# A third score buffer in the last head, the router batch by batch, and halved tiles at its end

## The diff under test

In the last head the score steps go round three pairs of banks instead of two, and the logits of batch 0 (without its tail) are computed there, half of them after step 3 and half after step 6. The tails are turned batch by batch, right after the four tiles of their batch, and the copies of rows are dealt out anew between ScalarE and VectorE. The `from_x` loads wait after each batch. The slot sums of the last batch stand ahead of the fold product, and the last addition to `s_all` and the turn of the first layer's rows are done in halves.

```diff
...
@@ -201,6 +201,8 @@
             return 6 if j % 2 == 0 else 4
         def step_bank(n, s):
+            if n == HEADS - 1:
+                return (2, 0, 6)[s % 3]
...
@@ -366,10 +371,8 @@
                     sp.wait_ge(sums_done, HEADS)
                 load_piece(PRE + i)
             for i in range(FROM_X):
-                if i == 0:
-                    sp.wait_ge(xn_full, tail_tile(0) + 1)
-                elif i == 4:
-                    sp.wait_ge(xn_full, tail_tile(1) + 1)
+                if i in (0, 2, 4, 6):
+                    sp.wait_ge(xn_full, QT * (i // 2 + 1))
                 load_piece(PRE + STAGED + i)
             sp.wait_ge(s_full, B)
...
@@ -579,7 +582,9 @@
                         pe.wait_ge(turn_free, 2 * min(n + 2, HEADS))
                 if n == 0 and s == 1:
                     pe.wait_ge(turn_free, 4)
-                if NT * n + s >= 2:
+                if n == HEADS - 1 and s >= 2:
+                    pe.wait_ge(exp_done, NT * n + max(s - 2, 0))
+                elif NT * n + s >= 2:
                     pe.wait_ge(exp_done, NT * n + s - 1)
                 b0 = step_bank(n, s)
...
@@ -635,6 +640,28 @@
                                            src[:, HALF * h:HALF * h + HALF], start=first, stop=not first)
                 mm.then_inc(sums_done, 1)
+            def logits(b, tiles=range(KD)):
+                if b < B - 1:
+                    pe.wait_ge(x_done, 2 * PAIRS * (b + 1))
+                else:
+                    pe.wait_ge(x_done, HEADS - 2)
+                    pe.wait_ge(x_last, 2)
+                    pe.wait_ge(e_done, b - 1)
+                    pe.wait_ge(l_saved, b - 1)
+                bank, cols = logits_bank(b), logits_columns(b)
+                for t in tiles:
+                    w = phi_sb[:, SLOTS * t:SLOTS * t + SLOTS]
+                    for c in range(4):
+                        mm = pe.matmul(ps[group_rows(c), bank, cols], w, x_t[:, PAIRS * b + t, P * c:P * c + P],
+                                       start=(t == 0), stop=(t == KD - 1))
+                if KD - 1 in tiles:
+                    mm.then_inc(l_full, 1)
+
+            def logits_of_tail(b):
+                for t in range(KD):
+                    pe.matmul(ps[group_rows(b), TAIL_LOGITS, 0:QLAST], phi_sb[:, SLOTS * t:SLOTS * t + SLOTS],
+                              x_t[:, PAIRS * b + t, P * (QT - 1):SQ], start=(t == 0), stop=(t == KD - 1))
+
             pe.wait_ge(ident_ready, 1)
             turn(0, 0)
...
@@ -650,6 +677,11 @@
                     if n + 1 < HEADS and s in JOB_STEPS:
                         row_max(n + 1, JOB_STEPS.index(s))
                     scores(n, s)
+                    if n == HEADS - 1 and s == 3:
+                        pe.wait_ge(phi_loaded, 16)
+                        logits(0, range(0, KD // 2))
+                    if n == HEADS - 1 and s == 6:
+                        logits(0, range(KD // 2, KD))
                 if n + 2 < HEADS:
                     turn(n + 2, 0)
...
@@ -692,14 +702,15 @@
                     mm = pe.transpose(ps[:, n % 3, P * f:P * f + P], x_t[:, PAIRS * b + f, P * t:P * t + P], ident[:])
                 mm.then_inc(xn_full, 1)
-            def tails_by_token(pair):
-                n, b = tail_tile(pair), 2 * pair
+            def tail_by_token(b):
+                n = x_tile(b, QT - 1)
                 wait_x(n - 3)
                 for f in range(KD):
-                    pe.transpose(ps[rows_of(0), n % 3, P * f:P * f + P], x_t[:, PAIRS * b + f, P * (QT - 1):SQ], ident[:])
-                for f in range(KD):
-                    mm = pe.matmul(ps[rows_of(1), n % 3, P * f:P * f + P], x_t[:, PAIRS * (b + 1) + f, P * (QT - 1):SQ],
-                                   ident[:], start=True, stop=True)
+                    out, x = ps[rows_of(b % 2), n % 3, P * f:P * f + P], x_t[:, PAIRS * b + f, P * (QT - 1):SQ]
+                    if b % 2 == 0:
+                        mm = pe.transpose(out, x, ident[:])
+                    else:
+                        mm = pe.matmul(out, x, ident[:], start=True, stop=True)
                 mm.then_inc(xn_full, 1)
...
@@ -738,14 +748,20 @@
                 mm.then_inc(s_full, 1)
             for b in range(B - 1):
-                logits(b)
                 if b > 0:
+                    logits(b)
+                    logits_of_tail(b)
                     slot_sums(b - 1)
                 for t in range(QT - 1):
                     by_token(b, t)
-                if b == 1:
-                    tails_by_token(0)
+                if b == 0:
+                    pe.wait_ge(e_done, 1)
+                    pe.wait_ge(l_saved, 1)
+                    logits_of_tail(b)
+                tail_by_token(b)
                 turn_e(b)
+            pe.wait_ge(x_last, 2)
+            logits_of_tail(B - 1)
             logits(B - 1)
             slot_sums(B - 2)
...
@@ -758,17 +774,18 @@
             pe.transpose(ps[:, 6, P:P + 1], row[0:1, :], ident[0:1, 0:1]).then_inc(ref_turned, 1)
             by_token(B - 1, 2)
             by_token(B - 1, 3)
-            tails_by_token(1)
+            tail_by_token(B - 1)
+            slot_sums(B - 1)
             pe.wait_ge(mass_ready, 1)
             pe.wait_ge(fold_ready, 1)
             pe.matmul(ps[:, 6, P + 1:P + 2], fold[:, :], e_mass[:, 0:1], start=True, stop=True).then_inc(den_full, 1)
-            slot_sums(B - 1)
             slot_sums_of_tails()
             pe.wait_ge(fold_w_ready, 1)
-            pe.wait_ge(s_ready, 1)
             for t in range(KD):
+                if t % 2 == 0:
+                    pe.wait_ge(s_ready, t // 2 + 1)
                 mm = pe.matmul(ps[:, 6, 3 * P + SLOTS * t:3 * P + SLOTS * t + SLOTS], s_all[:, P * t:P * t + P],
                                w_fold[:, :], start=True, stop=True)
...
@@ -793,15 +810,17 @@
                 pe.transpose(ps[:, 2, P * b:P * b + P], l_sb[:, P * b:P * b + P], ident[:])
             pe.transpose(ps[0:QLAST, 3, 0:P], l_sb[:, P * B:P * B + QLAST], ident[:]).then_inc(lt_full, 1)
             pe.wait_ge(sum_ident_ready, 1)
-            pe.wait_ge(h1_copied_a, 1)
-            pe.wait_ge(h1_copied_v, 1)
             for t in range(FT):
-                mm = pe.matmul(ps[:, 6, SLOTS * t:SLOTS * t + SLOTS], h_sb[:, P * t:P * t + P], sum_ident[:, :],
-                               start=True, stop=True)
-            mm.then_inc(ht_full, 1)
-            pe.wait_ge(htm_ready, 1)
+                if t % 2 == 0:
+                    pe.wait_ge(h1_copied_a if t < FT // 2 else h1_copied_v, t % (FT // 2) // 2 + 1)
+                mm = pe.matmul(ps[:, ht_bank(t // (FT // 2)), SLOTS * (t % (FT // 2)):SLOTS * (t % (FT // 2)) + SLOTS],
+                               h_sb[:, P * t:P * t + P], sum_ident[:, :], start=True, stop=True)
+                if t % (FT // 2) == FT // 2 - 1:
+                    mm.then_inc(ht_full, 1)
             for e in range(E):
                 for half in range(2):
+                    if e == 0:
+                        pe.wait_ge(htm_ready, half + 1)
                     for c in (2 * half, 2 * half + 1):
                         wait_piece(pe, PIECES // 2 + 4 * e + c)
...
-            copy_rows(x_tile(0, 0))
+            act.wait_ge(sums_done, HEADS)
             exp_logits(0)
-            copy_rows(x_tile(0, 2))
+            copy_rows(0, 0)
+            copy_rows(0, 2)
+            copy_rows(0, QT - 1)
             exp_logits(1)
             copy_slot_sums(0)
-            copy_rows(x_tile(1, 0))
-            copy_rows(x_tile(1, 2))
-            copy_rows(tail_tile(0))
+            copy_rows(1, 1)
+            copy_rows(1, 3)
             exp_logits(2)
             copy_slot_sums(1)
-            copy_rows(x_tile(2, 1))
-            copy_rows(x_tile(2, 3))
+            copy_rows(2, 0)
+            copy_rows(2, 2)
+            copy_rows(2, QT - 1)
...
             act.wait_ge(piece_used, PIECES // 2)
-            nc.scalar.activation(h_sb[:, 0:BANK], ps[:, 4, :], ACT.Copy).then_inc(h1_copied_a, 1)
-            act.wait_ge(ht_full, 1)
+            for h in range(2):
+                nc.scalar.activation(h_sb[:, HALF_BLOCK * h:HALF_BLOCK * h + HALF_BLOCK], ps[:, 4, HALF_BLOCK * h:HALF_BLOCK * h + HALF_BLOCK],
+                                     ACT.Copy).then_inc(h1_copied_a, 1)
             act.wait_ge(ht_zeroed, 1)
-            nc.scalar.activation(own_columns(ht_m), by_slot(6, FT), ACT.Relu).then_inc(htm_ready, 1)
+            for h in range(2):
+                act.wait_ge(ht_full, h + 1)
+                nc.scalar.activation(own_columns(ht_m[:, FT // 2 * h:FT // 2 * h + FT // 2, :]), by_slot(ht_bank(h), FT // 2),
...
@@ -1288,6 +1318,7 @@
                 if n + 1 < HEADS:
                     add_pair(n)
                 else:
+                    top_logits(0)
                     add_last(n)
             divide_x(HEADS - 2)
...
+            def save_logits(b):
+                dve.wait_ge(e_done, b + 1)
```

(87 more changed lines are left out.)

## The computation

```
# attention: B=4, H=8, S=1152, D=64; q is averaged in pairs, so 576 queries
scores = scale * q_pool @ k.T
attn   = softmax(scores)                     # over the 1152 keys
x      = (attn @ v) -> [2304 tokens, 512]    # 4 batches of 576 tokens
# soft mixture: 8 experts, 4 slots each, hidden 1024
logits = x @ phi                             # [2304, 32]
slot_input = softmax(logits over tokens).T @ x
h = relu(slot_input[e] @ w1[e]);  slot_out[e] = h @ w2[e]
x = softmax(logits over slots) @ slot_out
# gated layer: 512 -> 2048 -> 512
h = x @ w_in
g = where(h >= 1, h, where(h <= -1, 0, (h + 1)**2 / 4))
out = g @ w_out
```

## Baseline

| | us |
|---|---|
| median of three runs (lowest to highest) | 762.87 (762.57 to 763.14) |
| the profiled execution | 763.25 |
| span of its trace | 761.4 |
| PE busy | 734.6 (96%) |
| DVE busy | 481.4 (63%) |
| POOL busy | 477.6 (63%) |
| ACT busy | 394.7 (52%) |

### Its profile

How to read it: one execution, slowest core, us unless ns; L and a number is a source line. 1 busy time by engine, 2 the same in 40 slices (tenths; PEclk the granted TensorE clock), 3 DMA queues, 4 the chain that set the end, 5 groups by cost and what they waited for, 6 DMA issues and landing times.

```text
span 761.4 us, 16903 instructions
## 1 busy us (share of the span) xinstructions
PE 734.6 (96%) x6414; PEld 546.7 (72%) x6414; DVE 481.4 (63%) x760; ACT 394.7 (52%) x781; POOL 477.6 (63%) x399
## 2 busy tenths in 40 slices
PE   4999999999999999999999999998999999999996
PEld 2777776777777777777677767433678888888885
DVE  7677676776867767767677646431895555555551
ACT  2565564665656646556466553212765444444442
POOL 1578888788787887878878772300784444444442
PEclk9999999999999999999999999999999999999999
DMA  3233334434434344343443207799501010101011
GB/s 100 66 90 83 104 99 137 117 102 131 108 109 146 92 133 117 107 134 99 138 117 97 82 18 269 274 386 386 207 0 43 0 43 0 41 0 41 1 41 42
DMA packets 51621, 81.82 MB, mean 107 GB/s; under 512 B 14556, under 2 KB 20572, under 8 KB 51548
## 3 DMA queue, kind: packets, MB, share of 16 engines
q1 hardware_dynamic: 51548, 80.83, 34.9%
HBM read 75.94 MB, written 4.79 MB: 106 GB/s over the span
## 4 chain that ended last, share of the span: by engine, by line
PE 84%; POOL 6%; DVE 3%; DMA 2%; issue 2%; ACT 1%; SPq 0%; POOLq 0%; ACTq 0%; DVEq 0%
PE ps L616 17%; PE ps L897 8%; PE ps L896 8%; PE ps L895 8%; PE ps L593 8%; PE ps L563 6%; PE ps L595 5%; PE ps L597 5%; PE ps L599 5%; POOL p_sum L457 4%; PE ps L627 3%; PE ps L528 2%; PE ps L885 2%; PE ps L785 2%; PE ps L533 2%
## 5 line engine op out<-in xcount | busy, mean ns | idle before, releaser
L457 POOL TENSOR_TENSOR p_sum<-p_sum,probs 128x576 f32<-128x576 f32 x158 | 235.1, 1488 | 23.2 <-ACT probs L966 0.9
L1223 DVE TENSOR_REDUCE mx<-ps 128x2 f32<-128x1024 f32 (+1 forms) x160 | 189.4, 1218 | 81.8 <-PE ps L563 79.8
L966 ACT ACTIVATE probs<-ps 128x576 f32<-128x576 f32 x288 | 184.0, 652 | 40.3 <-PE ps L599 26.7
L496 POOL TENSOR_TENSOR g_lo<-g_buf,g_hi 128x384 fp32r<-128x384 f32 x96 | 102.2, 1067 | 99.0 <-ACT g_hi L1119 99.0
L616 PE MATMUL ps<-probs,v_sb 128*64 128x288 f32 x1152 | 146.8, 409 | 0.1
L616 PEld LDWEIGHTS ps<-probs,v_sb 128*64 128x64 f32 x1152 | 79.9, 137 | 56.1 <-issue 5.2
L1440 DVE SCALAR_TENSOR_TENSOR v_buf<-u_buf 128x384 f32<-128x384 f32 x96 | 61.1, 636 | 86.9 <-ACT u_buf L1112 86.3
L895 PE MATMUL ps<-wo_hi,g_hi 128*128 128x512 f32 x288 | 112.9, 392 | 1.1 <-POOL g_lo L496 1.0
L897 PE MATMUL ps<-wo_lo,g_hi 128*128 128x512 f32 x288 | 113.2, 393 | 0.0
L896 PE MATMUL ps<-wo_hi,g_lo 128*128 128x512 f32 x288 | 112.9, 392 | 0.0
L1112 ACT ACTIVATE u_buf<-ps,half 128x384 f32<-128x384 f32 x96 | 55.6, 581 | 93.4 <-PE ps L885 93.4
(11 more groups left out here) (202 smaller groups left out, 1086.3 us busy)
## 6 DMA issues: line engine op xcount, KB each, us to landing
pre<-in_moe_w SPq DMA_DIRECT2D x45, 512.0 KB, 5.3
k_raw<-in_k SPq DMA_DIRECT2D x32, 288.0 KB, 4.0
v_sb<-in_v SPq DMA_DIRECT2D x32, 288.0 KB, 3.5
q_raw<-in_q SPq DMA_DIRECT2D x32, 256.0 KB, 2.6
from_x<-in_moe_w SPq DMA_DIRECT2D x9, 512.0 KB, 6.3
out<-o_stage SPq DMA_DIRECT2D x36, 128.0 KB, 2.3
p_inv<-inv_dram SPq DMA_DIRECT2D x62, 72.0 KB, 2.7
staged<-in_moe_w SPq DMA_DIRECT2D x8, 512.0 KB, 6.4
```

The lines of the kernel that those rows point to most:

```text
L457: nc.gpsimd.tensor_tensor(total, total, probs[:, u, :], ALU.add).then_inc(probs_added, 1)
L966: nc.scalar.activation(dst, ps[:, b0:b0 + 2, 0:HALF], ACT.Exp, scale=SCORE_SCALE).then_inc(exp_done, 1)
L1223: top = nc.vector.tensor_reduce(mx[0:w, NC * t:NC * t + 2], ps[0:w, b:b + 2, :], AX.X, ALU.max)
```

## On the chip

The edit hardly moved the run time (-0.19%).

Over 20 runs each the kernel took 763.58 us before and 761.75 us after. These are medians. The ratio used here goes by all the runs, whose means are 763.38 and 761.96 us: it is 0.9981 (95% interval 0.9974 to 0.9988), 1.4 us less, where 3.6 us less was forecast (759.3, range 757.9 to 760.9). The forecast counted from 762.87 us, the median of three runs before; the 0.7 us by which twenty runs lie above it are no part of the change. The profiled execution after took 762.43 us, its span is 760.3 us.

What follows compares the result with a forecast made beforehand. The prediction took the DMA stream of weight loads, not TensorE, to bound the kernel: 2.7 us from two from_x pieces plus 0.9 us from an earlier gap end make 3.6 us, 762.9 to 759.3 us, range 757.9 to 760.9.

Steps and rivals of the forecast that it cites:

- The bound: Second expert layer: its end waits 12.76 us on reloaded weight pieces, so the DMA stream counts and everything behind moves along.
- Two pieces ahead of the last gap: Router's from_x loads: six instead of four through before the last DMA gap, 2 x 1.36 = 2.7 us less behind it.
- 5 + 2 + 20 pieces run without a pause: Weight stream from the last gap on: these pieces were said to run without a pause, at 1.36 us per 512 KB.
- The reloads hide: TensorE's saving of 1 us or so from halves and the new end order: hidden by the reloads, absent from the sum.
- Earlier end of the gap: Last head and router up to the last turned tile: TensorE's gain ends the DMA gap earlier; 0.9 us kept.
- The forecast wait of TensorE for VectorE's copy behind the reciprocal: Tail of batch 0: needs a bank VectorE copies only after its 1.95 us reciprocal; most of the head's gain is lost.
- The rival that was named: Router: reciprocal copies and new ring order delay the last turned tile some 3.5 us, giving 763.7 us; no separate chance given.

## Looking back

### Why the prediction was wrong

The main cause lies in the queue of weight loads, pieces of 512 KB. The last transfer gap of the router is the time up to some 484 us in which the DMA engines stand almost still, because the last loads over `x_t` (from_x) wait for the tiles of batch 3. The change made the queue behind this gap two pieces shorter, and it then ran empty before the first expert layer had released places for the last 20 loads, the reloads. The holes between 490 and 496 us took back most of the 2.7 us that the two pieces had given. With the first expert's matmuls left out and its places released early, the holes closed and the changed kernel took 760.03 us, ratio 0.9958 to before instead of 0.9981; the same done to the kernel before gave 1.0002.

- **The bound was right.** The prediction said that the end of the second layer hangs on the weight stream and that all behind it moves with it. After the change that layer still waits 13.26 us for reloads, and the time from the start of its last matmuls to the end is 237.8 us in both kernels.
- **Two pieces ahead of the last gap: right in mechanism, mostly given back.** The prediction put 2 x 1.36 = 2.7 us on six from_x loads instead of four being through before the gap. With the loads held back as before, and the rest of the change kept, the kernel still gained 0.8 us (ratio 0.9989), so the early loads brought only about 0.6 us net, which is within the noise of the two ratios but far from 2.7. With the holes closed by the early release, the stretch from the last from_x issue to the last matmuls is 2.45 us shorter than with the loads held back (37.62 against 40.07), close to the 2.7.
- **The step that failed: "5 + 2 + 20 pieces run without a pause".** These are the five from_x loads behind the gap, the two loads that follow them (from_rows) and the 20 reloads. That is what the trace of before shows, and the prediction took it over for a queue of 3 + 2 + 20. But the 20 reloads are not free to go: each waits until the first layer has used what lies in its place. Before, the 7 pieces issued from 483.1 us on kept the engines busy until about 494 us, and the first release came at 490.5. After, 5 pieces last until between 491 and 491.5 us, and with the first reload issued at 489.81 the stream is back only from about 492 us on. The reloads begin at the third of the first expert's four places, so its release lets two of them go; the next waits for the second release at 491.5 us. Up to 496 us 570 KB are missing, 1.5 us of the stream. With the first expert left out and its places released early, the stretch from the last from_x issue to the last matmuls is 1.91 us shorter.
- **"The reloads hide" what the halves and the new order of the end save: wrong for the same reason.** The prediction put this saving at 1 us or so and counted it as nothing. Once the queue runs out, the start of the first layer sets when the reloads begin. Counted from the last from_x issue, the first layer began after 4.85 us instead of 5.40 (487.82 - 482.97 and 488.52 - 483.12), 0.55 us less, while the queue had lost 2.7 us of work. No run varies this saving alone, so this is read from the traces and not tested.
- **Earlier end of the gap, 0.9 us: about right.** From the start of the last head to the last from_x issue the trace shows 0.68 us less (32.87 against 33.55), and 0.8 us was measured with the early loads taken out. The forecast wait of TensorE for VectorE's copy behind the reciprocal is there (1.17 us between its matmuls); without the reciprocal that stretch is 1.24 us shorter and the time 1.5 us. The gain in this stretch needs the third score buffer: with the last head's scores back on two pairs of banks it takes 33.82 us, 0.95 more than after and 0.27 more than before.
- **The rival that was named** (TensorE held up in every batch, the last turned tile 3.5 us later, 763.7 us) did not come: the last from_x issue, which waits for that tile, came 0.68 us earlier. The one that mattered, the queue running dry before the first release, was not named at all.

The sum from the traces: 0.68 us from the earlier gap end, 2.72 from the two pieces, less the holes of 1.5 to 1.9; that is 1.5 to 1.9 where the traces differ by 1.64 us and the times by 1.4. What stays open: with the early loads taken out, the stretch behind the last issue was still 0.4 us shorter than before (40.07 against 40.49). No run here explains it, but two executions with equal times, of the kernel before and of that kernel with the first expert left out, differ by as much there (40.49 and 40.86). How the holes divide between the moment of the first release and the two places it frees was tried and not settled: with the second expert's four places released first the ratio was 0.9975, and in the traced execution TensorE's clock had fallen to half, which moved the release itself.

### What to carry to other kernels

A transfer moved to an earlier time is worth its length only if what stands behind it in the queue can follow: look up the release that the next load waits for, and compare the moment when the queue would run out with it. A wait that costs nothing today because the queue is full may have a slack of only two or three transfers. Here, before the change, the reloads had about 3.5 us between their first issue (490.5) and the end of what was queued (about 494), of which some 2 us are needed until data flows, and the change took 2.7.

### What the runs showed of the hardware

- TensorE's granted clock fell from 1.0 to 0.5 (from 2.4 to 1.2 GHz) at the start of the first layer in five traces, all of variants of the changed kernel: with the first expert left out, with the from_x loads held back, without the reciprocal, with two experts exchanged, and with two pairs of banks. In the last it stayed there for over 6 us, in the others for about half as long. It did not fall there in the traces of before, of after, and of before with the first expert left out. Ahead of the fall TensorE stands in short waits for VectorE. With two experts exchanged it was busy 1.30 of 2 us from 484 to 486 and 1.62 of 2 us up to 488; with the first expert left out, 1.50 and 1.05. But after was busy 1.38 and 1.23 us in these windows, and before 2.00 and 0.96, and both kept their clock. The Trainium skill, "TensorE: Matmul & The Clock Gate", section "What's actually happening", says that the clock gate passes half of the pulses when the engine has been idle and all when it is busy. The traces agree in the two levels; but here the clock fell with the engine busy at least half of each of these windows. What decides between the traces that fell and those that did not stays open.
- Such a fall delays the first release: from the start of the first layer to the first reload it is 1.98 us at full clock (490.50 - 488.52) and 3.63 and 3.71 us at half (with two experts exchanged, with two pairs of banks). With a full queue that left no hole: with the from_x loads held back the stream moved 382 GB/s and more in each 2 us from 488 to 494. With the short queue and two pairs of banks the hole went down to 56 GB/s. The 20 runs of the changed kernel spread over 2.5 us (760.81 to 763.31), those of before over 1.6. The mean clock of a run does not sort them: the nine of the changed kernel at 0.998 and 0.999 have a median of 761.75 us, the eleven at 0.995 to 0.997 one of 761.71. With two pairs of banks it does: 762.05 us for five runs at 0.998 and 0.999, 763.82 for six at 0.993 to 0.997. That mean does not tell where the clock fell: in seven of the eight traces it was also under full speed from 755 to 760 us, at the end of the kernel.
- Between the issue of the first reload and the stream's recovery lie about 2 us: issued at 489.81, the 0.5 us slices read 184, 90, 315 and 401 GB/s from 491.0 us on.
